# Attention outputs computed feature by token in four 32-column quarters of the TensorE array

**Profile.** How to read it: one execution, slowest core, us unless ns; L and a number is a source line. 1 busy time by engine, 2 the same in 40 slices (tenths; PEclk the granted TensorE clock), 3 DMA queues, 4 the chain that set the end, 5 groups by cost and what they waited for, 6 DMA issues and landing times.

```text
span 786.5 us, 12244 instructions
## 1 busy us (share of the span) xinstructions
PE 713.0 (91%) x4481; PEld 685.9 (87%) x4481; DVE 431.4 (55%) x829; ACT 249.2 (32%) x481; POOL 138.1 (18%) x207
## 2 busy tenths in 40 slices
PE   6787979998999989999899888999899997999698
PEld 5677879997998979998799887999789996999598
DVE  6885964357632775439744395436764296116511
ACT  2546422153222622134221542215321342125112
POOL 2543220023000230003200132002400023002200
PEclk9976999999899998999999999999999999999899
DMA  7771102112011112020220310211220200000000
GB/s 201 196 225 23 33 9 41 27 45 41 18 24 46 37 31 41 1 71 1 41 41 1 79 35 1 41 36 36 41 41 1 61 12 0 1 22 10 1 1 31
DMA packets 107837, 32.23 MB, mean 41 GB/s; under 512 B 100591, under 2 KB 106250, under 8 KB 107786
## 3 DMA queue, kind: packets, MB, share of 16 engines
q1 hardware_dynamic: 99840, 18.88, 12.2%
q10 hardware_dynamic: 7946, 12.60, 4.6%
HBM read 26.75 MB, written 4.72 MB: 40 GB/s over the span
## 4 chain that ended last, share of the span: by engine, by line
issue 56%; PE 23%; POOL 9%; DVE 7%; ACT 3%; DMA 1%; POOLq 0%; ACTq 0%; SPq 0%; DVEq 0%
POOL g_lo L364 6%; PE bank L612 3%; PE bank L614 3%; PE bank L613 3%; PE bank L602 3%; PE bank L604 3%; PE bank L603 3%; PE bank L681 2%; DVE scratch L547 1%; DMA q_in<-in_q_dram 1%; POOL rstd L369 1%; PE bank L655 1%; DVE scratch L553 1%; DVE k_hat L524 1%; DVE decay L511 1%
## 5 line engine op out<-in xcount | busy, mean ns | idle before, releaser
L582 DVE SCALAR_TENSOR_TENSOR g_lo<-bank,g_hi 128x384 fp32r<-128x384 f32 x96 | 53.4, 557 | 179.2 <-ACT g_hi L442 179.2
L442 ACT ACTIVATE g_hi<-bank 128x384 fp32r<-128x384 f32 x96 | 47.3, 492 | 248.1 <-PE bank L604 248.1
L547 DVE SCALAR_TENSOR_TENSOR scratch<-scratch,small_t 128x384 f32<-128x384 f32 x128 | 79.2, 622 | 84.2 <-ACT scratch L431 80.5
L364 POOL TENSOR_TENSOR g_lo<-scratch,g_hi 128x384 fp32r<-128x384 f32 x64 | 66.6, 1041 | 227.7 <-DVE g_hi L559 227.7
L602 PE MATMUL bank<-xn_hi,w_ch_hi 128*128 128x384 f32 x288 | 102.0, 354 | 2.8 <-DVE xn_lo L587 2.8
L612 PE MATMUL bank<-w_ch_hi,g_hi 128*128 128x384 f32 x288 | 99.5, 345 | 0.2
L604 PE MATMUL bank<-xn_hi,w_ch_lo 128*128 128x384 f32 x288 | 99.2, 344 | 0.0
L603 PE MATMUL bank<-xn_lo,w_ch_hi 128*128 128x384 f32 x288 | 99.0, 344 | 0.0
L614 PE MATMUL bank<-w_ch_lo,g_hi 128*128 128x384 f32 x288 | 97.2, 337 | 0.0
L613 PE MATMUL bank<-w_ch_hi,g_lo 128*128 128x384 f32 x288 | 97.1, 337 | 0.0
L612 PE MATMUL bank<-w_out_hi,g_hi 128*128 128x384 f32 x192 | 68.1, 355 | 22.4 <-POOL g_lo L364 22.4
(11 more groups left out here) (80 smaller groups left out, 1311.4 us busy)
## 6 DMA issues: line engine op xcount, KB each, us to landing
a_in<-in_alpha_dram SPq DMA_DIRECT2D x24, 192.0 KB, 3.5
k_in<-in_k_dram SPq DMA_DIRECT2D x24, 192.0 KB, 2.7
q_in<-in_q_dram SPq DMA_DIRECT2D x24, 192.0 KB, 3.2
v_in<-in_v_dram SPq DMA_DIRECT2D x24, 192.0 KB, 3.3
scratch<-in_moe_w_ch_dram ACTq DMA_DIRECT2D x12, 384.0 KB, 4.0
out_dram<-scratch ACTq DMA_DIRECT2D x24, 192.0 KB, 1.9
scratch<-in_moe_w_in_dram ACTq DMA_DIRECT2D x6, 256.0 KB, 3.9
scratch<-in_moe_w_out_dram ACTq DMA_DIRECT2D x4, 384.0 KB, 5.6
```

Source lines behind the costliest of these rows:

```text
L364: nc.gpsimd.tensor_tensor(g_lo[:, n % LAG, :], cv[:, n % LAG, :], g_hi[:, n % LAG, :].bitcast(F32), ALU.subtract).then_inc(glo_done, 1)
L442: nc.scalar.activation(g_hi[:, n % LAG, :], ps_h[n % 2][:, 0:W], ACT.Relu).then_inc(zhi_done, 1)
L547: nc.vector.scalar_tensor_tensor(out=cv[:, n % LAG, :], in0=h[:, n % 2, w + tap:w + tap + W], scalar=taps[:, tap, n:n + 1], in1=cv[:, n % ...
L582: nc.vector.scalar_tensor_tensor(out=g_lo[:, n % LAG, :], in0=ps_h[n % 2][:, 0:W], scalar=0.0, in1=g_hi[:, n % LAG, :].bitcast(F32), op0=A ...
```

**Old kernel.**

| | before |
|---|---|
| time, median of 3 runs | 790.58 us (789.47 to 792.36) |
| profiled execution, its time | 788.2 us |
| its span | 786.5 us |
| mean granted TensorE clock | 0.964 of full |
| TensorE matmul busy | 713.0 us (91%), 4481 records |
| TensorE weight load busy | 685.9 us (87%), 4481 records |
| VectorE busy | 431.4 us (55%) |
| ScalarE busy | 249.2 us (32%) |
| GpSimd busy | 138.1 us (18%) |

**Computes.**

```python
for t in range(S):                       # per batch and head; q, k, v, alpha: (4, 8, 768, 48)
    state = alpha[t][:, None] * state + outer(k[t], v[t])
    y[t] = q[t] @ state
x = y.transpose(0, 2, 1, 3).reshape(B, S, H * D)          # (4, 768, 384)
h = relu(x @ w_in)                                        # 384 -> 1024
x = (h * sigmoid(conv3_over_tokens(h, conv_w))) @ w_out   # 1024 -> 384
xn = (x - mean) / sqrt(var + 1e-6) * g_ln
out = x + relu(xn @ w_ch1) @ w_ch2                        # 384 -> 1536 -> 384
```

**Patch.** The two operands of the output products change places: 32 columns of the state or of v are the stationary operand and 128 tokens of q or of the masked scores the moving one, so that the outputs come out feature by token, without the copy to rows and the transposes back. A product writes 32 partitions, a quarter of the array's columns. As a head has 48 features, each pair of heads is cut into three parts of 32: the first 32 of one head, the last 32 of the other, and the 16 of each between them, which share a quarter (v is padded with zeros to 64 for it). Features then stand in another order, so the rows of w_in are loaded in that order, by four transfers of 32 rows for each piece in place of one of 128.

```diff
@@ -36,7 +36,22 @@
     TAPS = conv_w.shape[0]
     NSM = TAPS * FT1 + CT
     assert D < HP and S % P == 0 and W == TPW * P and WH <= 512 and C == CT * P and TAPS == 3 and TPW <= CT
+    assert C == 8 * D and D == 48 and NP == 4
+    Q = 32
+    QT = P // Q
+    def place(p, part):
+        tile, quarter = [((2 * p) // QT, (2 * p) % QT), (CT - 1, p), ((2 * p + 1) // QT, (2 * p + 1) % QT)][part]
+        return slice(quarter * Q, (quarter + 1) * Q), slice(tile * P, (tile + 1) * P)
+    def rows_of_quarters(tile):
+        if tile == CT - 1:
+            return [2 * D * p + Q for p in range(NP)]
+        return [D * hd + (D - Q) * (hd % 2) for hd in range(QT * tile, QT * (tile + 1))]
     LOW_BY_POOL = ("w_out", "w_ch2")
     low_by_dve, low_by_pool = [], []
...
@@ -163,14 +178,13 @@
         a_in = sb("a_in", [P, 2, H, HP])
         q_in = sb("q_in", [P, H, HP])
         k_in = sb("k_in", [P, H, HP])
-        v_in = sb("v_in", [P, H, D])
+        v_in = sb("v_in", [P, H, HP])
...
         state = sb("state", [P, NP, 2 * D])
-        x_row = sb("x_row", [P, C])
...
@@ -293,6 +305,9 @@
         def pool_makes(n):
             return pieces[n][0] in LOW_BY_POOL
+        def transfers_to(n):
+            return sum(16 * QT if pieces[i][0] == "w_in" else 16 for i in range(n % NSLOT, n + 1, NSLOT))
         def staging_over(engine):
             for i in range(NSLOT):
                 engine.wait_ge(s_wlo[i], (NPIECE - 1 - i) // NSLOT + 1)
...
@@ -332,10 +347,11 @@
             nc.gpsimd.memset(a_in[:, :, :, D:HP], 1.0).then_inc(s_const, 1)
             nc.gpsimd.memset(k_in[:, :, D:HP], 0.0).then_inc(s_const, 1)
             nc.gpsimd.memset(q_in[:, :, D:HP], 0.0).then_inc(s_const, 1)
+            nc.gpsimd.memset(v_in[:, :, D:HP], 0.0).then_inc(s_const, 1)
...
-            pool.wait_ge(s_const, 6)
+            pool.wait_ge(s_const, 7)
...
@@ -384,12 +400,17 @@
             def stage_piece(n):
                 name, t, first, m, src = pieces[n]
-                act.dma_start(stage[n % NSLOT][:, 0:m].rearrange("p (t n) -> p t n", t=src.shape[1]), src).then_inc(s_stage[n % NSLOT], 16)
+                if name == "w_in":
+                    c = first - t * F1
+                    for i, row in enumerate(rows_of_quarters(t)):
+                        act.dma_start(stage[n % NSLOT][i * Q:(i + 1) * Q, 0:m], w_in[row:row + Q, c:c + m]).then_inc(s_stage[n % NSLOT], 16)
+                else:
+                    act.dma_start(stage[n % NSLOT][:, 0:m].rearrange("p (t n) -> p t n", t=src.shape[1]), src).then_inc(s_stage[n % NSLOT], 16)
             def piece(n):
                 name, t, first, m, src = pieces[n]
-                act.wait_ge(s_stage[n % NSLOT], 16 * (n // NSLOT + 1))
+                act.wait_ge(s_stage[n % NSLOT], transfers_to(n))
                 scale = gain[:, t:t + 1] if name == "w_ch1" else 1.0
                 nc.scalar.activation(wts[name][0][:, first:first + m], stage[n % NSLOT][:, 0:m], ACT.Copy, scale=scale).then_inc(s_whi, 1)
                 if n >= BEHIND and n - BEHIND + NSLOT < NPIECE:
...
@@ -411,11 +432,8 @@
                         if has_update(n):
                             act.wait_ge(krow_turned, updates_before(it, n) + 1)
                             nc.scalar.activation(k_row[:, :], banks(w, n)[0][:, :], ACT.Copy).then_inc(krow_copied, 1)
-                    elif what == "out":
+                    elif what == "x":
                         act.wait_ge(y_done, chunks(it, n + 1))
-                        nc.scalar.activation(x_row[:, :], banks(w, n)[1][:, 0:C], ACT.Copy).then_inc(y_copied, 1)
-                    elif what == "x":
-                        act.wait_ge(x_turned, chunks(it, n + 1))
                         o = (n % NCH) * P
                         nc.scalar.activation(xt_hi[:, :, o:o + P], banks(w, n)[1][:, 0:C].rearrange("p (c t) -> p c t", c=CT),
                                              ACT.Copy).then_inc(xhi_done, 1)
...
@@ -670,17 +688,19 @@
                 pe.wait_ge(scores_copied, it * (2 * NCH) + 2 * u + 2)
                 if u % NCH > 0:
                     pe.wait_ge(state_done, updates_before(it, u))
-                    for p in range(NP):
-                        pe.matmul(ps_f[:, 2 * D * p:2 * D * (p + 1)], q_hat[u % 2][:, p * P:(p + 1) * P], state[:, p, :],
-                                  start=(p == 0), stop=False, skip_group_check=True)
-                for i in range(2):
-                    pe.wait_ge(scores_masked, it * (2 * NCH) + 2 * u + i + 1)
-                    for p in range(NP):
-                        hd = 2 * p + i
-                        ins = pe.matmul(ps_f[:, D * hd:D * (hd + 1)], sc[:, i, p * P:(p + 1) * P],
-                                        v_in[:, hd, :], start=(u % NCH == 0 and hd == 0), stop=(i == 1 and p == NP - 1),
-                                        skip_group_check=True)
+                    for p, part in [(p, part) for p in range(NP) for part in (0, 2)] + [(p, 1) for p in range(NP)]:
+                        at, cols = place(p, part)
+                        pe.matmul(ps_f[at, cols], state[:, p, Q * part:Q * (part + 1)], q_hat[u % 2][:, p * P:(p + 1) * P],
+                                  start=(part != 1 and p < NP // 2), stop=False, skip_group_check=True)
+                pe.wait_ge(scores_masked, it * (2 * NCH) + 2 * u + 2)
+                wide = [(p, i, 2 * i, HP * i + (D - Q) * i) for p in range(NP) for i in range(2)]
+                narrow = [(p, i, 1, Q + (D - Q) * i) for i in range(2) for p in range(NP)]
+                for p, i, part, e in wide + narrow:
+                    at, cols = place(p, part)
+                    values = v_in[:, 2 * p:2 * p + 2, :].rearrange("s i e -> s (i e)")
+                    ins = pe.matmul(ps_f[at, cols], values[:, e:e + Q], sc[:, i, p * P:(p + 1) * P],
+                                    start=(u % NCH == 0 and part != 1 and p < NP // 2), stop=(part == 1 and i == 1), skip_group_check=True)
                 ins.then_inc(y_done, 1)
             def update(it, w, u):
...
@@ -690,15 +710,8 @@
                     pe.wait_ge(krow_copied, updates_before(it, u) + 1)
                     for p in range(NP):
                         ins = pe.matmul(ps_g[:, 2 * D * p:2 * D * (p + 1)], k_row[:, p * P:(p + 1) * P],
-                                        v_in[:, 2 * p:2 * p + 2, :], start=True, stop=True)
+                                        v_in[:, 2 * p:2 * p + 2, 0:D], start=True, stop=True)
                     ins.then_inc(u_done, 1)
-            def x(it, w, u):
-                pe.wait_ge(y_copied, chunks(it, u + 1))
-                ps_f = banks(w, u)[1]
-                for c in range(CT):
-                    ins = pe.transpose(ps_f[:, c * P:(c + 1) * P], x_row[:, c * P:(c + 1) * P], ident[:, :])
-                ins.then_inc(x_turned, 1)
             def hid(it, w, f):
                 if f == 0:
...
@@ -748,13 +761,13 @@
                 pe.transpose(bank[6][:, 0:NSM], small[:, :], ident[0:NSM, 0:NSM]).then_inc(small_turned, 1)
             def run(it, w, plan):
-                stages = {"small": turn_small, "a": a, "qk": qk, "sc": scores, "kt": turn_keys, "out": outputs, "upd": update, "x": x, "hid": hid, "proj": proj,
+                stages = {"small": turn_small, "a": a, "qk": qk, "sc": scores, "kt": turn_keys, "out": outputs, "upd": update, "hid": hid, "proj": proj,
                           "norm": norm, "z": z, "proj2": proj2}
                 for what, n in plan:
                     if what in stages:
                         stages[what](it, w, n)
-            pe.wait_ge(s_const, 7)
+            pe.wait_ge(s_const, 8)
             run(0, LEAD, FIRST)
             staging_over(pe)
             pe.wait_ge(small_done, 1)
```

More of the change, by code:

```diff
@@ L233, in gated_attention_conv_mlp_kernel @@
         y_done = sem("y_done")
-        y_copied = sem("y_copied")
-        x_turned = sem("x_turned")
         xhi_done = sem("xhi_done")
@@ L319, in load_values @@
                 sp.wait_ge(y_done, chunks(it, u))
-                sp.dma_start(v_in[:, :, :], src(v, it, u)).then_inc(v_loaded, 16)
+                sp.dma_start(v_in[:, :, 0:D], src(v, it, u)).then_inc(v_loaded, 16)
             with sp.Fori(0, B) as it:
```

**Effect.** Change in run time: -2.3%.

| | before | after |
|---|---|---|
| time, median | 790.03 us (789.01 to 792.36, 4 runs) | 772.77 us (768.74 to 774.16, 4 runs) |
| ratio | | 0.9767, 95% interval 0.9739 to 0.9796 |
| profiled execution, its span | 786.5 us | 772.3 us |
| mean granted TensorE clock | 0.964 | 0.971 |
| TensorE matmul busy | 713.0 us, 4481 records | 686.0 us, 5113 records |

The kernel is 17.3 us faster by the medians (2.2%; the ratio over the runs gives 2.3%) and 14.2 us by the two profiled spans. TensorE has 632 records more and yet 27 us less of busy time.

A forecast was written before the change was run, and what follows sets the result against it. TensorE, busy 91% of the span, was taken as only sometimes the limit where the change acts. Savings of 7.4 and 5.6 us less 3 us for transfers gave 10 us, 780.6 rounded to 781 us, between 773 and 804 us.

The forecast's parts named there:

- The price of the products: Output products per chunk: quarters pass four at a time, 14 groups of 0.11 us and 0.29 us make 1.83 us, 0.89 less.
- The saving per chunk: Attention outputs of each chunk: 0.89 us from shorter products plus about 0.35 us from three dropped transposes, 1.24 us.
- The windows: Six chunks amid the second MLP save in full, 7.4 us; fourteen beside waits save a quarter of 1.24 us each.
- the fourteen beside waits: Chunks whose outputs stand beside TensorE's waits, which take up the rest; counted at a quarter of the 1.24 us saving.
- The transfers: ScalarE in the lead-in issues w_in pieces in 24 transfers instead of 6; 3 us allowed as a cost.
- The lead-in: Four chunks before the staging wait, counted at a quarter of 1.24 us each, with 3 us lost to transfers.
- of the other eighteen I count a quarter: Four lead-in chunks and fourteen beside waits keep a quarter of their 1.24 us, together 5.6 us.
- The rival to slower: Output products: quarters gain no more than halves, 73 ns a record, 4.1 us a chunk, near 806 us; slower overall 0.30.
- the unrounded sum of 10.0 us: Whole kernel: 7.4 us from six chunks plus 5.6 us from eighteen, less 3 us for transfers; 780.6 us.

**Why the prediction was wrong: the products came out as forecast, the lead-in was counted too low.**

The main cause of the 17.3 us is that the attention outputs need less of TensorE: 1.67 us for a chunk with a carried state, in place of 2.59 us amid the second MLP, and no transposes, which took 0.24 to 0.33 us at full clock in the windows. With the new products in the lead-in alone, and the old ones in the windows, the kernel took 783.44 us: the windows give the larger part, about 10 us. What makes the new products cheap is that four quarters of the array work together: with the products merely reordered so that each quarter's follow one another, the same 56 records took 3.38 us a chunk and the kernel 798.85 us, slower than the kernel before.

- **The price of the products** was taken from the score products, which pass two at a time in 0.11 us: 14 groups of four and a start and tail, 1.83 us a chunk. That step was right; it measured 1.67 us. A four passes in 0.11 us (24 records in 0.68 us, 212.17 to 212.85), and a record on a quarter that works alone takes 0.11 us as well (starts at 170.29, 170.40 and 170.51 us with the products in order of quarter), so the quarters give a factor of four. The Trainium skill, page "TensorEngine Tiling (Array Packing)", section "Theoretical Speedup", gives "Up to 4×" for 32 columns. These traces agree with it, at 128 moving columns in float32.
- **The saving per chunk**, forecast as 1.24 us with the transposes, measured 0.92 + 0.24 = 1.16 us amid the second MLP where a chunk has a carried state. Right for these. The forecast overlooked that the first chunk of each sequence, four of 24, has no carried state: amid the second MLP such a chunk gave 0.33 + 0.24 = 0.57 us, a new wait for the mask included.
- **The windows.** Six chunks amid the second MLP were to count in full and the fourteen beside waits by a quarter: 7.4 + 14 x 0.31 = 11.8 us. The two traces show 10.6 us, and the medians with and without the new products in the windows 10.7 us. Right in size, and 1.2 us too much, at least in part because three of the six chunks amid the second MLP have no carried state. In the sixth window, at full clock throughout, the second MLP gives 0.93 us and the stretch before it, with two chunks, 0.69 us.
- **The transfers.** 3 us were allowed for 24 transfers in place of 6; with one transfer per piece the lead-in ends 3.9 us earlier. Right, within the 0.9 us by which the end of the same lead-in differed between two kernels' traces.
- **The lead-in: the step that failed.** The forecast was "of the other eighteen I count a quarter", and with that the four chunks of the lead-in at 0.31 us each, 1.2 us. The lead-in ended 3.6 us earlier although the transfers cost 3.9, so these chunks gave about 7.5 us. The forecast took the wait that ends the lead-in, for the end of the weight staging, as fixed beside them; but the staging itself waited for these outputs. Two things were overlooked. First, ScalarE also makes the high parts of the weights there, and the lead-in ends with the low parts made from the last of them; its copy of the outputs to rows stood ahead of them in its program and made it wait 11.0 us in the lead-in. With this copy put back alone, the lead-in ended 3.2 us later (2.3 us against another trace of the same lead-in) and the kernel took 776.11 us. Second, the fourth chunk meets a granted clock of 0.50, so that its products cost about double and the shorter ones save 1.85 us in place of 0.92. The remaining 4.4 us of the lead-in (7.5 less 3.2, before rounding 7.56 less 3.15) are put down to the shorter products and the absent transposes; this is argued, as they were not tried one by one.
- **The rival to slower** said that a product's two records cannot overlap, so that quarters gain no more than halves and each record costs 73 ns; a record cost 30 ns.

The forecast was 781 us, a gain of 9.6 us, in a range down to 773 us; the gain was 17.3 us. Against the unrounded sum of 10.0 us the difference is 7.3 us. The lead-in gives 5.4 of it (3.6 us gained where 1.2 less 3 = 1.8 us lost was forecast), the windows take 1.2 away, and 3.1 are not explained by stages: the profiled executions differ by 14.2 us, the medians by 17.3, and single runs of the changed kernel lie 5.4 us apart. TensorE's granted clock goes with these differences: seven runs of the kernel before reach from 787.25 us at a mean of 0.972 to 795.38 us at 0.952, and the changed kernel from 768.74 us at 0.979 to 774.16 us at 0.971. At the same mean of 0.972 one run of each took 787.25 and 772.06 us, 15.2 us apart, so some 2 us of the 17.3 may go with the clock; whether the change itself raises it was not tested.

The wait and the half clock of the lead-in, before: ScalarE's wait over the lead-in (us, times, longest) and its timeline, then TensorE's, then TensorE's granted clock in that stretch (PEclk, the third value from the end).
```profile
ACT x_row L416 <- PE bank L681: 11.0, 4, 4.1
```
```profile
56.46 0.49 ACT L416 ACTIVATE x_row<-bank 128x384 f32<-128x384 f32 x1 [4.15 <-PE bank L681]
...
56.85 0.83 ACT L394 ACTIVATE w_ch_hi<-scratch 128x768 fp32r<-128x768 f32 x1
58.89 0.49 ACT L420 ACTIVATE xt_hi<-bank 128x384 fp32r<-128x384 f32 x1 [1.21 <-PE bank L700]
```
```profile
51.23 1.86 PE L675 MATMUL bank<-state,q_hat 128*128 128x96 f32 x8
52.88 3.54 PE L681 MATMUL bank<-v_in,sc 128*128 128x48 f32 x16
56.22 1.99 PE L692 MATMUL bank<-v_in,k_row 128*128 128x96 f32 x8
58.00 0.85 PE L700 MATMUL bank<-ident,x_row 128*128 128x128 f32 x3
```
```profile
51.23:58.78 7.55, 7.55 (x37) 7.22 (x36) 4.80 (x8) 2.30 (x4) 3.15 (x3) 0.50 0.71 196
```
After, the same place on ScalarE and on TensorE:
```profile
51.89 0.85 ACT L415 ACTIVATE w_ch_hi<-scratch 128x768 fp32r<-128x768 f32 x1
...
54.34 0.49 ACT L438 ACTIVATE xt_hi<-bank 128x384 fp32r<-128x384 f32 x1 [1.60 <-PE bank L702]
```
```profile
51.06 1.51 PE L694 MATMUL bank<-q_hat,state 128*32 128x128 f32 x24
52.34 1.93 PE L702 MATMUL bank<-sc,v_in 128*32 128x128 f32 x32
54.20 1.23 PE L712 MATMUL bank<-v_in,k_row 128*128 128x96 f32 x8
```
Before, the outputs of the fourth chunk took 4.99 us at half clock (51.23 to 56.22); ScalarE stood 4.15 us for them and held a weight piece (56.85) behind its copy, and the high part of the attention result came at 58.89, 2.67 us behind the outputs, as TensorE's transposes back stood behind the products of the next state. After, the outputs take 3.14 us (51.06 to 54.20), the weight piece runs at 51.89, during the products, and the high part comes at 54.34, 0.14 us behind the outputs and 4.5 us earlier than before. At the start of this chunk the two kernels were 0.2 us apart.

**What to carry to other kernels.**

Products with few output features are worth turning round, so that 32 of them are the stationary columns, when the order deals them round the four quarters of the array; the same products quarter by quarter lost here more than the change had won (798.85 against 772.77 us). Count what a removed copy gives not by its length but by what stands behind it in its engine's program: of 24 copies of 0.49 us the four in the lead-in, which held weight pieces, cost 2.3 to 3.2 us, and the twenty in the windows nothing that shows. A permutation of rows made by more and smaller transfers is paid at the issuing engine, 0.43 to 0.61 us for each here, and counts where that engine has work that others wait for: of these transfers the first twelve fell in a wait and cost nothing, and the next eight held up ScalarE's work in the lead-in.

**What the runs showed of the hardware.**

- Four float32 products of 32 stationary and 128 moving columns on the four quarters cost 30 ns a record (1.67 us over 56; a four each 0.11 us), and 60 ns a record when each quarter's follow one another (3.38 us over 56), where neighbouring quarters still overlap. A record alone on its quarter cost 0.11 us (starts at 170.29, 170.40 and 170.51 us). Products of 128 stationary columns cost about 110 ns a record with 48 moving columns (1.73 us over 16, 220.60 to 222.33).
- The four transfers of 64 KB of a piece occupied ScalarE's queue for 1.73 to 2.43 us (five of the six pieces), 0.43 to 0.61 us each; with one transfer per piece, one of 256 KB took 0.33 to 0.82 us, the first 0.36, and the first of 384 KB 0.45 us. Here the number of transfers set the cost of issue, not their size.
- In both kernels TensorE's granted clock was 0.50 (the 1.2 GHz level) while it computed the outputs of the fourth chunk, after an idle stretch of 3.8 us (before) and 3.9 us (after) in which it waited for VectorE's low part.
